# Transform stage: three of a half batch's four weight pieces are stored and reloaded ahead of the wait for free row buffers

## The diff under test

In each half batch, for all batches but the last, SyncE handles pieces 4h, 4h+1 and 4h+2 before it waits for `x_used[h]` and issues the five row loads; piece 4h+3 follows behind them. Before, one piece stood ahead of that wait and three behind it. The number of loads, stores and bytes is the same.

```diff
                 def batch_loads(b):
                     for h in range(2):
-                        split_pieces(b, (4 * h,), False)
+                        split_pieces(b, range(4 * h, 4 * h + 3), False)
 
                         sp.wait_ge(x_used[h], b + 1)
                         following = x[b + 1:b + 2, :, :] if isinstance(b, int) else x[bass.ds(b + 1, 1), :, :]
                         load(h, following.rearrange("o n m -> (o n) m"))
-                        split_pieces(b, range(4 * h + 1, 4 * h + 4), False)
+                        split_pieces(b, (4 * h + 3,), False)
```

## The program it belongs to

```python
X = np.fft.fft(x, axis=1)            # x: (8, 3072, 256)
X = np.fft.fft(X, axis=2)
x = X.real.astype(np.float32).reshape(B * S, D)
# twice, with weights of its own each time; the second layer takes logits = x @ w_gate
logits = xn @ en.T / tau             # rows and expert vectors normalised
expert_idx = np.argmax(logits, axis=1)
gate_w = probs[np.arange(N), expert_idx]
for e in range(8):
    mask = expert_idx == e
    h = np.maximum(x[mask] @ w1[e], 0.0)           # 256 -> 1024
    out[mask] = gate_w[mask, None] * (h @ w2[e])   # 1024 -> 256
```

## Where the time went without the edit

| | |
|---|---|
| time, median of 3 (lowest to highest) | 2881.15 us (2880.06 to 2885.58) |
| profiled execution's own time; its span | 2881.01 us; 2877.5 us |
| TensorE matmuls, busy over the span | 2680.9 us (93%) |
| VectorE busy | 1310.2 us (46%) |
| ScalarE busy | 1137.9 us (40%) |
| VectorE busy from 190 to 255 us | 58.56 of 65 us |
| TensorE busy from 190 to 255 us | 53.73 of 65 us |

### Profiler output for the unedited kernel

The page is one execution under the profiler, slowest core; times in us unless marked ns, Lnnn a source line. Parts: engine busy times, 40 slices in busy tenths (PEclk is TensorE's granted clock), DMA queues, the critical chain, the costliest instruction groups (busy, mean ns, idle before and its releaser), DMA issues. The chain is left out here.

```text
span 2877.5 us, 63106 instructions
## 1 busy us (share of the span) xinstructions
PE 2680.9 (93%) x22938; PEld 2427.9 (84%) x22938; DVE 1310.2 (46%) x3916; ACT 1137.9 (40%) x2375; POOL 624.6 (22%) x639
## 2 busy tenths in 40 slices
PE   5877884699999999999999969999999999999998
PEld 5767774699999999999999958999999999999997
DVE  8888883244444444444444433232333333323232
ACT  3444452243443434444344324343333333334332
POOL 2445536111111111111111111111111111111111
PEclk9888886899999999999999989999999999999999
DMA  8568746336355545353635232253341523254220
GB/s 275 177 192 231 225 141 179 100 101 233 100 189 172 167 156 183 118 183 97 225 110 189 62 127 71 80 188 133 116 152 51 197 74 112 69 209 144 88 92 28
DMA packets 250196, 412.55 MB, mean 143 GB/s; under 512 B 41354, under 2 KB 192671, under 8 KB 236704
## 3 DMA queue, kind: packets, MB, share of 16 engines
q1 hardware_dynamic: 221568, 332.60, 36.2%
q0 software_dynamic: 28320, 75.94, 7.7%
HBM read 776.27 MB, written 133.29 MB: 316 GB/s over the span
## 5 line engine op out<-in xcount | busy, mean ns | idle before, releaser
L1168 DVE SCALAR_TENSOR_TENSOR m_hT_low<-m_hbank,m_hT_high 128x512 bf16<-128x512 f32 (+1 forms) x824 | 554.0, 673 | 1387.1 <-ACT m_hT_high L1281 1387.1
L1350 PE MATMUL m_hbank<-m_xT_low,up_high 128*128 128x256 bf16 (+1 forms) x3296 | 755.5, 272 | 0.0
L1352 PE MATMUL m_hbank<-m_xT_top,up_low 128*128 128x256 bf16 (+1 forms) x3296 | 745.7, 270 | 0.0
L1370 PE MATMUL m_ybank<-down_high,m_hT_low 128*128 128x264 bf16 (+1 forms) x3184 | 732.7, 278 | 0.0
L1372 PE MATMUL m_ybank<-down_low,m_hT_high 128*128 128x264 bf16 (+1 forms) x3184 | 728.8, 272 | 0.0
L1281 ACT ACTIVATE m_hT_high<-m_hbank 128x512 fp32r<-128x512 f32 (+1 forms) x824 | 480.6, 583 | 575.5 <-PE m_hbank L1352 575.3
L1347 PE MATMUL m_hbank<-m_xT_high,up_high 128*128 128x256 f32 (+1 forms) x3296 | 588.7, 301 | 6.0 <-DVE m_xT_low L1156 6.0
L1313 ACT ACTIVATE m_yr<-m_ybank,m_meta 128x264 f32<-128x264 f32 (+1 forms) x398 | 169.4, 475 | 780.7 <-PE m_ybank L1372 780.5
L1347 PEld LDWEIGHTS m_hbank<-m_xT_high,up_high 128*128 128x128 f32 x3296 | 443.2, 190 | 17.6 <-DVE m_xT_low L1156 7.2
L1367 PE MATMUL m_ybank<-down_high,m_hT_high 128*128 128x264 f32 (+1 forms) x3184 | 432.5, 288 | 1.0 <-issue 1.0
L1141 POOL DMA_INDIRECT records<-m_yr,m_idx x199 | 193.6, 973 | 1003.8 <-DVE m_idx L1226 916.1
(11 more groups left out here) (195 smaller groups left out, 2131.6 us busy)
## 6 DMA issues: line engine op xcount, KB each, us to landing
up_high<-w_high SPq DMA_DIRECT2D x210, 1024.0 KB, 6.3
down_high<-w_high SPq DMA_DIRECT2D x103, 1056.0 KB
up_low<-w_low SPq DMA_DIRECT2D x210, 512.0 KB, 8.4
down_high<-w_high SPq DMA_DIRECT2D x104, 1024.0 KB, 5.4
down_low<-w_low SPq DMA_DIRECT2D x103, 528.0 KB
down_low<-w_low SPq DMA_DIRECT2D x104, 512.0 KB, 6.8
m_xt<-records SPq DMA_DIRECT2D x192, 258.0 KB, 3.0
m_raw<-in_weights SPq DMA_DIRECT2D x66, 249.0 KB, 3.0
```

The lines of the kernel that those rows point to most:

```text
L1168: nc.vector.scalar_tensor_tensor(hT_low[:, j % 2, 2 * i:2 * i + 2, 0:w], hbank[i][:].rearrange("p (c t) -> p c t", c=2)[:, :, 0:w], 0.0, h ...
L1350: nc.tensor.matmul(h, top_half(up_high[:, j % 2, at:at + P]), xT_low[:, c, 0:w], start=False, stop=False, skip_group_check=True)
L1352: done = nc.tensor.matmul(h, up_low[:, j % 2, at:at + P], xT_top[:, c, 0:w], start=False, stop=(c == 1), skip_group_check=True)
L1370: nc.tensor.matmul(y, hT_low[:, j % 2, c, rows], top_half(down_high[:, j % 2, cols]), start=False, stop=False, skip_group_check=True)
```

## Expected

VectorE was taken to pace the transform stage and TensorE to bound the expert stages. Starting second transforms 2.5 us sooner gave 15 us over six batches, plus about 1 us from the first: 2865 us, range 2855 to 2877.

## Timing with the edit

Faster: a run takes 0.55% less time than it did.

| | before | after |
|---|---|---|
| time, median of 5 (lowest to highest) | 2882.51 us (2880.06 to 2889.53) | 2868.41 us (2864.57 to 2872.01) |
| ratio, 95% interval | | 0.9945 (0.9934 to 0.9956) |
| profiled execution's own time; its span | 2881.01; 2877.5 us | 2864.57; 2862.1 us |
| TensorE matmuls / VectorE / ScalarE busy | 2680.9 / 1310.2 / 1137.9 us | 2674.3 / 1309.9 / 1137.7 us |
| first matmul of the expert stages | 522.83 us | 508.07 us |

The kernel became faster by 14.1 us between the medians. VectorE and ScalarE did the same work in the same time. The first matmul of the expert stages came 14.76 us sooner, and the spans differ by 15.4 us, so nearly the whole gain was made in the transform stage.

A forecast was written before the change was run, and what follows sets the result against it.

The forecast's parts named there:

- the chain of waits: Transform stage: VectorE waits 25.0 us for rows, TensorE 20.6 us before second transforms, ScalarE 34.2 us for late raw pieces.
- two of the three stops a batch: ScalarE, transform stage: both stops for the two raw pieces reloaded ahead of the rows should go; 18 waits took 34.2 us.
- the third stop: ScalarE's stop for the piece still behind the rows, with as many bytes ahead of it; part of it was left.
- The mis-sized term: Transform stage: second transform starts 2.5 us sooner, out of 3.35 us that it waits; six batches give 15 us.
- The clock of TensorE: Transform stage: shorter idleness may keep TensorE's clock up in some batches, which could add some us.
- The first batch: First transform batch: a gain of about 1 us, beside 15 us from six batches.
- its sum: Transform stage: 15 us from six batches and about 1 us from the first; the last has no pieces behind it.
- The price: SyncE's row loads issue about 2 us later; hidden, as they start at 210.24 us and are first read at 244.60 us.
- The other side: SyncE brings rows late, VectorE stops 2 us in each of 14 half batches: 2909 us; slower by over 0.2% had 0.04.

## Looking back

### Why the prediction was right, and which term was off

The main cause of the gain: SyncE's queue brought the raw weight pieces late, ScalarE met them in its fixed order ahead of copies out of PSUM that the second transform needs, and VectorE, which paces the stage, waited for that transform's rows. (A late piece shows as a stop: ScalarE idle until the piece has landed.) The change cut VectorE's waits for these rows from 50.8 to 36.2 us, and the expert stages began 14.76 us sooner. Two runs isolate the cause. With only ScalarE's order altered, so that late pieces stand behind these copies, and SyncE's order as before, the kernel took 2858.15 us against 2881.7 us. With all four pieces of a half batch ahead of the row loads it took 2856.06 us against 2885.72 us.

Point by point:

- The prediction was a gain of 16 us, to 2865 us in a range of 2855 to 2877 us; measured were 14.1 us between the medians and 2868.41 us. The direction, the place and the chain of waits hold.
- It said that two of the three stops a batch would go. They went: 18 stops became 6 between 100 and 450 us. It also expected the third stop to shrink, with as many bytes ahead of that piece as before. That stop grew instead, from 9.9 us in six batches to 16.1 us, as ScalarE now gets to the piece sooner and waits there. The piece itself came sooner: its reload was issued as late as before, 6.7 us after the start of the half batch's first transform against 6.8 us, averages over six batches, but ScalarE could start on it 6.1 us after the issue instead of 7.8 us. So the last stop ended 12.8 us after that start instead of 14.5 us.
- The mis-sized term was that the second transform would start 2.5 us sooner in each of six batches. TensorE's wait ahead of it fell from 20.6 to 11.2 us there, 1.6 us a batch. What counts is when the last stop ends, not how long it is, and not the sum of the stops: with the stores of two pieces ahead and their reloads behind again, the stops summed to 29.7 us, near the 34.2 us of before, but the last ended after 13.8 us, and the kernel took only 2872.57 us against 2885.72 us.
- The clock of TensorE, left as "could add some us" and not in the sum, made up for most of that. That the total came within 2 us of the forecast is in part luck: a term that was too large and one that had no price nearly cancelled. Second transforms of 96 equal matmuls took 11.48 us at full clock and up to 14.39 us otherwise; the time above 11.48 us fell from 9.3 to 4.3 us over the six batches. 9.4 and 5.0 us together are 14.4 us, beside the 14.6 us that VectorE's waits lost. These are sums of one execution each, and single batches differ: in the one looked at the second transform began 2.02 us sooner, at full clock in both kernels, and VectorE waited 1.4 us less.
- The first batch was to bring about 1 us. It brought none: its second transform began at 61.22 us instead of 60.69 us, behind a wait of 2.14 us.
- The prediction counted both halves' pieces as moved, but its sum was of the second half's stops alone, which was right. With the change made in the first half batch alone the ratio was 1.0002 (0.9992 to 1.0011), and in the second alone 0.9948 (0.9931 to 0.9964), beside 0.9945 for both.
- The price was nothing, as forecast. The row loads were to issue about 2 us later; in the batch looked at they began 0.35 us ahead of the first transform instead of 2.45 us. VectorE waited for input rows once, at the start of the kernel (3.4 us, 3.8 us before), and in the batch looked at the rows were read 30.6 us after their loads began. The other side, rows so late that the time ends at 2909 us, did not come about even with all four pieces ahead of them.

What stays open: how the gain divides between stores and reloads. With the stores alone ahead most of it stayed. With the reloads alone ahead the ratio was 0.9974 (0.9964 to 0.9985), but there ScalarE waited 29.3 us for the stores that now came late, so that run doesn't price the reloads by themselves. Nor is it shown whether the order of transfers is worth something beyond ScalarE's order: all four pieces ahead gave a ratio of 0.9893 (0.9877 to 0.991), ScalarE's order alone 0.9914 (0.9897 to 0.993), and the intervals overlap.

### What to carry to other kernels

Where an engine does two jobs in one fixed order, a late transfer for the side job is paid only if it stands ahead of work that the paced engine waits for; look at when the last such stop ends, not at the sum of the stops. It can be cured at either end: by issuing the small urgent transfers ahead of the large ones with tens of microseconds of slack (14 us with two of three, 30 us with all), or by moving the side job behind the urgent work (23.5 us without touching a transfer). A shorter wait of TensorE can pay twice, as its clock may stay up in the work behind it.

### What was unexpected of the hardware

The length of a wait alone didn't tell whether TensorE came out of it at half clock. In the kernel before, a second transform behind 3.35 us of idleness took 11.48 us, all at full clock. With the change in the second half batch alone, one behind 1.75 us took 13.14 us; the granted clock was 1.00 in that wait and 0.62 on average in the 3.33 us behind it:

```profile
223.17 13.14 PE L804 MATMUL rbank<-rowm,vt 128*128 128x137 f32 x96 [1.75 <-ACT vt L904]
```

And taking two pieces away from behind the row loads did not bring the one left over to the queue any sooner. In the batch looked at its reload was issued at 213.18 us in the changed kernel, 6.9 us after the second half batch's first transform began, and at 219.33 us before, 6.6 us after it. SyncE's five row loads took 5.47 us to issue instead of 3.02 us. They now followed right behind the stores and the reload of a third piece; before, SyncE had issued nothing for 5.2 us ahead of them. That this is the reason is not shown.
